# Reordering three engines' steps inside a fused attention and mixer loop: ScalarE's drains and exp, GpSimd's add, VectorE's mask

### What is the reference?

```python
scores = scale * q @ k.T
thresh = max(scores, axis=-1) - tau
scores = where(scores >= thresh, scores, -1e9)
attn   = exp(scores - max(scores));  attn = attn / (sum(attn) + 1e-9)
out    = attn @ v                                # 4 x 8 x 576 x 64
# x: heads joined, 4 x 576 x 512
h = maximum(x.transpose(0, 2, 1) @ w_tok1, 0) @ w_tok2
u = x + h.transpose(0, 2, 1)                     # then the channel mixer and the gated part
```

### What was edited?

On ScalarE, in step 2 of every pair, the exp of the mixed unit now stands behind the drains `drain_u(g - 4, 0, 0)` (even pairs), `normalise_short` and `drain_tail(at, 2)` instead of ahead of them. On GpSimd, in odd pairs from 5 to 15, `add_u(g - 4)` no longer stands behind the wait for the scores of unit 3. On VectorE, in step 2 of odd pairs from 3 on, head 0 of unit 3 is masked ahead of the mixed unit's copy, head 1 behind it. No arithmetic is added or removed.

```diff
--- before.py
+++ after.py
@@ -533,11 +533,11 @@
                 if 2 <= k < PAIRS + 2:
                     scores_start(at, 0)
                     round_x(at)
+                    if not even and 5 <= k < PAIRS:
+                        add_u(g - 4)
                     scores_start(at, 1)
                     if even and k >= 4:
                         rest_of_token(g - 1, 1)
-                    if not even and 5 <= k < PAIRS:
-                        add_u(g - 4)
                     rest_of_x(at)
                 if k == PAIRS + 1:
                     add_u(g - 4)
@@ -761,8 +761,6 @@
                     if s == 4 and at.units:
                         drain_turned_probs(at, s, (1,))
                     ahead = at.unit(s + 2)
-                    if ahead:
-                        exp_unit(ahead, at if s == 4 else None)
                     if s == 2:
                         if at.mix:
                             drain_u(g - 4, 0, 0)
@@ -770,8 +768,10 @@
                             normalise_short(g - 1, k - 1)
                         if at.units:
                             drain_tail(at, 2)
-                        if k == PAIRS + 1:
-                            unit(0, 2, 3)
+                    if ahead:
+                        exp_unit(ahead, at if s == 4 else None)
+                    if s == 2 and k == PAIRS + 1:
+                        unit(0, 2, 3)
                     if s == 3:
                         if at.hid:
                             drain_hidden(at, 0)
@@ -882,19 +882,20 @@
                     nc.vector.tensor_scalar(negs[:, i, h, :].rearrange("p (c s) -> p c s", c=2), raw_of[h], neg_scale[:, 0:1], None, ALU.mult, ALU.min,
                                             accum_out=neg_max[:, i, h:h + 1]).then_inc(max_done, 1)
 
-            def mask(unit):
+            def mask(unit, heads=(0, 1)):
 
                 g, k, t = unit
                 i = slot_of(k, t)
-                if NT * k + t >= 2:
-                    if t == 1:
-                        dve.wait_ge(t_done, NT * g)
-                    else:
-                        dve.wait_ge(tail_turned, FULL * g + max(t - 1, 0))
-                if t == 0 and k >= 1:
-                    dve.wait_ge(sum_done, g)
-                dve.wait_ge(thr_done, NT * g + t + 1)
-                for h in range(2 if t < FULL else 1):
+                if 0 in heads:
+                    if NT * k + t >= 2:
+                        if t == 1:
+                            dve.wait_ge(t_done, NT * g)
+                        else:
+                            dve.wait_ge(tail_turned, FULL * g + max(t - 1, 0))
+                    if t == 0 and k >= 1:
+                        dve.wait_ge(sum_done, g)
+                    dve.wait_ge(thr_done, NT * g + t + 1)
+                for h in heads if t < FULL else (0,):
                     dve.wait_ge(exp_done, tiles_to(g, t) + h + 1)
                     nc.vector.scalar_tensor_tensor(out=prob[:, i, h * S:(h + 1) * S], in0=negs[:, i, h, :],
                                                    scalar=thresh[:, i, h:h + 1], in1=exps[i][:, h, :],
@@ -940,12 +941,15 @@
             def body(at):
                 for s in range(NT):
                     two, one = at.unit(s + 2), at.unit(s + 1)
+                    ahead = one and s == 2 and at.k % 2 == 1 and at.k >= 3
+                    if ahead:
+                        mask(one, (0,))
                     if two:
                         copy_out(two)
                     if s == 4 and at.units:
                         invert_sums(at)
                     if one:
-                        mask(one)
+                        mask(one, (1,) if ahead else (0, 1))
                     if s == 1 and at.k == PAIRS:
                         split_first_u()
                     if s == 3 and at.pv:
```

### Where does the old version spend its time?

One profiled execution on the slowest core, in us unless ns is written; L12 is line 12 of the kernel. 1 busy time (PEld: TensorE's weight loads), 2 busy tenths in 40 slices (PEclk: granted clock), 3 DMA queues, 4 the chain that ended last, 5 costly groups with the idle time before them and its releaser, 6 DMA issues.

```text
span 839.9 us, 15190 instructions
## 1 busy us (share of the span) xinstructions
PE 819.9 (98%) x5656; PEld 668.2 (80%) x5656; DVE 417.6 (50%) x829; ACT 413.4 (49%) x914; POOL 257.4 (31%) x202
## 2 busy tenths in 40 slices
PE   8989999999999998899999999999999999999998
PEld 4657777777777766788888888888899999898996
DVE  6887888788878775311201211211214819065380
ACT  4878888788888873121210211211115737265561
POOL 0161222233323225450200200200391727438170
PEclk9999999999999999999999999999999999999999
DMA  9311111111112113000000000000320010100101
GB/s 266 113 48 49 49 48 47 47 47 47 47 53 84 20 38 114 1 1 1 0 1 1 0 1 1 1 0 1 138 64 2 1 51 1 50 13 0 50 0 62
DMA packets 20906, 32.70 MB, mean 39 GB/s; under 512 B 4416, under 2 KB 11136, under 8 KB 20864
## 3 DMA queue, kind: packets, MB, share of 16 engines
q1 hardware_dynamic: 20864, 32.13, 11.9%
HBM read 27.41 MB, written 4.72 MB: 38 GB/s over the span
## 4 chain that ended last, share of the span: by engine, by line
PE 92%; DVE 3%; ACT 2%; issue 2%; POOL 0%; ACTq 0%; DVEq 0%; POOLq 0%
PE score L1244 18%; PE score L1359 12%; PE score L1040 7%; PE out_t L1259 4%; PE turn_y L1259 4%; PE turn_x L1259 4%; PE mixed L1259 4%; PE out_t L1135 4%; PE out_t L1344 4%; PE mixed L1135 4%; PE mixed L1187 3%; PE turn_x L1066 3%; PE turn_y L1344 3%; PE mixed L1344 3%; PE turn_x L1344 3%; DVE prob L899 2%
## 5 line engine op out<-in xcount | busy, mean ns | idle before, releaser
L962 DVE SCALAR_TENSOR_TENSOR h<-score,h 128x512 fp32r<-128x512 f32 (+1 forms) x60 | 38.3, 638 | 243.5 <-ACT h L728 243.5
L728 ACT ACTIVATE h<-score 128x512 fp32r<-128x512 f32 (+1 forms) x60 | 33.3, 555 | 250.5 <-PE score L1244 250.5
L882 DVE TENSOR_SCALAR_CACHE_REDUCE negs<-score,neg_scale 128x576 f32<-128x576 f32 x144 | 112.6, 815 | 54.5 <-PE score L1040 39.1
L899 DVE SCALAR_TENSOR_TENSOR prob<-negs,thresh,exps 128x576 f32<-128x576 f32 x144 | 129.0, 928 | 0.3 <-ACT thresh L629 0.3
L624 ACT ACTIVATE exps<-negs,neg_max 128x576 f32<-128x576 f32 x144 | 106.1, 774 | 2.2 <-DVE negs L882 1.5
L1040 PE MATMUL score<-qk 64*128 64x288 f32 x512 | 86.3, 434 | 2.0 <-DVE negs L882 1.5
L1244 PE MATMUL score<-uh,w1h 128*128 128x512 f32 (+1 forms) x240 | 86.9, 368 | 0.0
L1244 PE MATMUL score<-uh,w1l 128*128 128x512 f32 (+1 forms) x240 | 86.9, 368 | 0.0
L1244 PE MATMUL score<-ul,w1h 128*128 128x512 f32 (+1 forms) x240 | 86.9, 368 | 0.0
L592 POOL TENSOR_TENSOR zl<-z,zh 128x512 fp32r<-128x512 f32 x32 | 54.1, 1692 | 98.9 <-ACT zh_t L820 98.9
L1040 PEld LDWEIGHTS score<-qk 64*128 64x128 f32 x512 | 47.6, 188 | 28.5 <-issue 13.3
(11 more groups left out here) (184 smaller groups left out, 1964.3 us busy)
## 6 DMA issues: line engine op xcount, KB each, us to landing
qk<-in_qk SPq DMA_DIRECT2D x16, 640.0 KB, 3.9
vm<-in_v SPq DMA_DIRECT2D x16, 320.0 KB, 4.2
result<-ostage SPq DMA_DIRECT2D x16, 256.0 KB, 2.1
w1f<-in_moe_w_ch SPq DMA_DIRECT2D x4, 768.0 KB, 10.9
w2f<-in_moe_w_ch SPq DMA_DIRECT2D x4, 768.0 KB, 7.3
wif<-in_moe_w_in SPq DMA_DIRECT2D x1, 2048.0 KB, 7.8
wof<-in_moe_w_out SPq DMA_DIRECT2D x8, 256.0 KB, 2.6
wt2f<-in_moe_w_tok SPq DMA_DIRECT2D x1, 576.0 KB, 9.6
```

The costliest lines, as they stand in the source:

```text
L882: nc.vector.tensor_scalar(negs[:, i, h, :].rearrange("p (c s) -> p c s", c=2), raw_of[h], neg_scale[:, 0:1], None, ALU.mult, ALU.min, accu ...
L899: nc.vector.scalar_tensor_tensor(out=prob[:, i, h * S:(h + 1) * S], in0=negs[:, i, h, :], scalar=thresh[:, i, h:h + 1], in1=exps[i][:, h, ...
L962: nc.vector.scalar_tensor_tensor(out=h3[:, n % RING, 1, 0:w], in0=hidden_banks[n % 4][:, 0:w], scalar=0.0, in1=h3[:, n % RING, 0, 0:w].bit ...
```

### How long did it take before?

| | value |
|---|---|
| time, median of 3 runs (lowest to highest) | 842.31 us (841.89 to 842.37) |
| the profiled execution: its time / its span | 841.7 us / 839.9 us |
| granted TensorE clock | 0.999 |
| busy: PE / PEld | 819.9 us (98%) / 668.2 us (80%) |
| busy: DVE / ACT / POOL | 417.6 (50%) / 413.4 (49%) / 257.4 us (31%) |
| chain that ended last | PE 92%, DVE 3%, ACT 2%, issue 2% |
| 100 to 300 us (in the attention loop): PE busy | 39.65 to 39.78 of every 40 us |
| same stretches: DVE / ACT / POOL busy | 32.0 to 32.9 / 33.8 to 33.9 / 11.6 to 12.7 of every 40 us |

### What was expected?

TensorE was taken to bound the attention loop, busy 39.7 of every 40 us, so only its short stalls could be won. Odd pairs -3.5 us plus even pairs +1.8 us gave -1.7 us: 840.6 us, range 838.6 to 843.0.

### Did it help?

Change in run time: -0.65%.

The changed kernel takes 836.86 us (median of 6 runs, 835.85 to 837.21) against 842.12 us for the kernel before in the same session (6 runs, 841.82 to 844.06). The ratio is 0.9935, 95% interval 0.9923 to 0.9947: faster by 0.65%, 5.3 us. The forecast was 840.6 us with a range down to 838.6; the direction was right, but the gain forecast was a third of what came, and the time lies outside the range.

What follows compares the result with a forecast made beforehand.

Steps and rivals of the forecast that it cites:

- The place of the gain: Odd pairs: TensorE's waits for the mask of unit 3's second head, ScalarE's short normalise and the tail's drain should all go.
- the odd term: Three TensorE stalls removed in each of the 7 odd pairs 3 to 15: about 0.5 us a pair, 3.5 us gained.
- The loss in the even pairs: Even pairs 4 to 14: ScalarE idles for a product, TensorE waits in step 4; about 0.3 us each, 1.8 us lost.
- That the saved time would reach the end: Attention loop: the stalls removed in odd pairs were counted in full as time saved, 3.5 us.
- The early add and mask: Odd pairs: mask fills VectorE's 0.40 us idle time; add leaves the 2.08 us mask's stretch for unit 1's masks, no loss.
- The strongest way to a slower kernel: Add delays unit 1's masks another 0.3 us on TensorE's path, odd stalls only move, even loss almost alone: 844 us.

### Why was the prediction right in direction and wrong in size?

**The main cause.** The kernel became 5.3 us faster because in step 3 of the odd pairs TensorE no longer waits in a row for VectorE's mask of unit 3's second head, for ScalarE's short normalise (its scaling of the last 64 rows of the product with V) and for its tail drain (its copy of the transposed last columns of the masked probabilities). The normalise and the drain had stood behind the exp of the mixed unit. The odd pair shrank from 19.64 to 18.87 us start to start; over the seven odd pairs 3 to 15 it comes to 5.3 us. With ScalarE's order alone the kernel took 838.77 us, 3.6 us less than before (19.15 us an odd pair); VectorE's early mask and GpSimd's early add bring the rest, but only on top of it: without ScalarE's order they left the time at 842.34 us against 842.39 before.

**The place of the gain: right.** The prediction named these three waits of TensorE in odd pairs, and the starts in the trace after show exactly these closed.

**The size of the odd term: the first step that failed.** The prediction took 0.5 us a pair: the idle times that the trace prints for the mask and the normalise, 0.17 and 0.23 us, and 0.1 more for the drain. Measured were 0.23 us for the mask, 0.35 for the normalise and 0.13 + 0.06 for what followed, 0.77 together. Over seven pairs this is 5.3 us instead of 3.5, and explains 1.8 of the 3.7 us by which the forecast missed. The printed idle time of TensorE counts from the modelled end of the matmul before it. The transposes here start 0.06 us apart but are each shown as 0.22 us long (their weight loads as 0.14), so the last one of a group covers a part of the gap behind it: 0.06 us at the mask, where a weight load carries the idle time, and 0.12 us at the normalise. In the kernel before, all printed waits of TensorE's matmuls from 100 to 300 us came to 0.9 us (four waits for the normalise), while the five odd pairs 5 to 13 gave back 5 x 0.77 = 3.85 us. The Trainium skill, page "Perfetto Trace Analysis", section "Per-instruction lifecycle: what the profiler-reported window actually captures", says that the profiler estimates TensorE's end times from the size of the instruction and an SBUF delay and does not observe them. The shown 0.22 us at a spacing of 0.06 us fits this, but no run here shows where a transpose really ended.

**The loss in the even pairs: the second step that failed, and outright.** The prediction took 0.3 us of loss in each of six even pairs, since ScalarE's first drain now waits for a product and ScalarE feeds TensorE in step 4. That mechanism exists: the wait is 0.20 us, and with the normalise put ahead of that drain an even pair shrank from 18.93 to 18.74 us. But the same order also ends the waits for the normalise and the tail drain in step 3 of even pairs, a gain that the prediction counted in odd pairs and put at nothing here. From `turn_out_tail` in step 2 to `turn_out` in step 3 the starts fell from 3.20 us (173.14 to 176.34) to 3.00 us (170.73 to 173.73), and to the first mixer product behind it from 3.62 to 3.35 us. Of the gain of 0.25 us that is left at the end of the pair the wait takes back 0.20. So gain and loss nearly cancel: -0.06 us a pair from pair 6 on, and with the old order put back in the even pairs only the kernel took 837.18 us, 0.9934 of before, where the changed kernel is at 0.9935. Pair 4 lost 0.19 us; its step 3 and 4 go as in the others, and the excess comes behind them, where a mask of VectorE took 1.77 us beside an add of GpSimd and TensorE came 0.22 us later to the next pair's tail transposes than in pair 6. The prediction had no term for that. Over the six even pairs -0.1 us came instead of +1.8 us, the other half of the error.

**That the saved time would reach the end: right, for a reason not given.** The prediction counted every gain in step 3 in full. ScalarE looked busy from step 2 of an even pair to step 4, so a gain there might have ended at its drains. In the kernel before, ScalarE's two drains in step 4 (L666, then L634, the drain of the turned tail of x) started 0.35 us apart (179.12 and 179.47), with the normalise put ahead of the waiting drain 0.16 us (177.68 and 177.84). So some 0.2 us there was most likely waiting for TensorE, though no idle time is printed, and an earlier TensorE pulled ScalarE along.

**The early add and mask: right in what they do.** The prediction expected the add to leave the stretch of the long mask and to fall onto the masks of unit 1 at no loss. The long mask took 0.81 us instead of 2.08, and a mask of unit 1 took 1.39 us (before 0.81) where VectorE had 0.77 us of idle time behind its masks, 0.26 us afterwards; no loss came of it. The strongest way to a slower kernel that it named, this delay on TensorE's path, did not happen. With the add left in its old place and the early mask in, the kernel took 838.19 us: the mask then only moves TensorE's wait from behind the scores of the next pair to ahead of them.

### What carries over to other kernels?

Where TensorE is near 100% busy, measure a stall by the distance between starts, in the stage with the stall and in one without it, and not by the printed idle time; here the two differed by a factor of 1.4 to 1.5 at each stall and of 4 over the loop. When an order is changed on an engine that feeds another at several points, write down the gain and the loss at each point for every kind of iteration: this one had a gain of 0.25 and a loss of 0.20 us in the same even pair. Waits in a row hide each other, so test the parts in combination: here VectorE's early mask and GpSimd's early add were worth 0.0 us without ScalarE's order, and with it each alone 0.05 us a pair or less, together 0.28 us.

### What did the runs show of the hardware that was not expected?

- GpSimd's two-input operation and VectorE's two-input mask stretch each other: a mask of 0.81 us took 2.08 us beside GpSimd's subtraction of 128x640 elements, which itself took 2.05 us instead of 1.55. VectorE's copy out of PSUM kept its 0.82 us beside such an operation. The Trainium skill, page "GPSIMD Engine Reference", section "8. Key points", names contention with VectorE instructions that have two SBUF inputs; the trace agrees.
- The granted clock of TensorE fell to half, the level of 1.2 GHz, for some 3.5 us in pair 2 in the profiled executions of the six experiments, but not in those of the kernel before and of the changed kernel. With ScalarE's order alone TensorE had idled 0.51 us and then, for a mask of VectorE, 1.33 us ahead of it; in the kernel before it idled 0.51 and 1.32 us at the same place, in the changed kernel 0.51 and 1.33 us, and both kept their clock (stretches of ScalarE's order alone, then of the kernel before; columns: stretch, its length, busy PE, PEld, DVE, ACT, POOL, granted clock, DMA share, GB/s):

```profile
58.00:60.00 2.00, 0.46 (x8) 0.35 (x8) 1.97 (x5) 0.96 (x2) 1.26 (x1) 1.00 0.71 284
61.00:64.00 3.00, 3.00 (x20) 2.61 (x20) 1.95 (x7) 2.30 (x6) 0.00 (x0) 0.50 0.03 5
```

```profile
59.00:61.00 2.00, 0.56 (x11) 0.48 (x13) 1.96 (x5) 0.66 (x3) 1.13 (x1) 1.00 0.50 195
61.00:64.00 3.00, 3.00 (x33) 2.50 (x34) 3.00 (x9) 2.58 (x5) 0.00 (x0) 1.00 0.00 0
```

  It cost about 1.1 us: with ScalarE's order alone the starts in pair 2 lay 0.87 us ahead of the kernel before and those in pair 3 lay 0.19 us behind. The comparison of pairs above is free of it, as it leaves out pair 2. By the mean clocks of the other runs the drop is most likely not bound to one kernel: the changed kernel's run at a mean granted clock of 1.000 took 835.85 us and its five others, at 0.997 or 0.998, 836.59 to 837.21 us, and of the kernel before most runs too lie at 0.998 or lower. So a difference of about 1 us between two single runs can be this alone. What decides whether the clock falls was not tried.
